# One operand pairing for scores and maxima in an attention and feed-forward kernel on one core

## The chip, the cores and the metric

The kernel runs on one core of a Trainium2 chip. The metric is the device time in microseconds (us) of one execution, as a median over runs. The core's engines each run their own list of instructions and meet by semaphores: TensorE (PE, matmuls; PEld its weight loads), VectorE (DVE), ScalarE (ACT), GpSimd (POOL), and SyncE (SP), which here issues nearly all DMA transfers.

## What is computed

Four batches, eight heads, 576 positions, 64 numbers a head. For each batch and head:

```
scores = 0.125 * q @ k.T                      # 576 x 576
cum    = cumsum(max(s, 0))
scores = where(key > query, -1e9, scores + min(-(cum[query] - cum[key]), 0))
attn   = exp(scores - max(scores));  attn = attn / (sum(attn) + 1e-9)
x      = attn @ v
```

The heads' results, side by side, are x of 576 x 512 for each batch. Two feed-forward blocks follow:

```
h  = relu(x @ w_in)                           # 512 -> 1024
c  = convolution of h over 3 positions, per channel
x  = (h * sigmoid(c)) @ w_out                 # 1024 -> 512
u  = x + ((x.T @ U) @ V).T                    # mixing over positions, rank 32
out = u + relu(u @ w_ch1) @ w_ch2             # 512 -> 2048 -> 512
```

## The kernel before

**Precision.** Most matmuls take float32r operands. A float32 number is split into a rounded high part and a low part (the rest), and products are summed of high with high, high with low and low with high. For the heads, ScalarE's `prepare` rounds k and q (`khh`, `qhl`: 128 partitions, as both halves hold the same 64 rows), and VectorE's `query_low` and `key_low` subtract to get the low parts.

**Scores.** Per head, scores are computed key by query in four chunks (`scores(a, h, c)`, a the batch, h the head, widths 320, 320, 512 and 448 queries). Each piece is two matmuls into one place of PSUM: `khh` (high, high) with `qhl` (high, low), over 128 rows, and `klc` (low of k, two rows of ones, two rows of the cumulative sum) with `qm` (high of q, two rows with the query's negated maximum, two rows of ones), over 68 rows. A bf16 matmul of the identity with a mask adds -1e9 where the key is later. ScalarE takes the exponential (`exponentials`), and `values(a, h, c)` multiplies it with v; a half of v's tile that is all ones gives the sums.

**Maxima.** The maximum must be known before. `max_scores(a, h, r)` computes high times high plus the cumulative sum once more, query by key, in three rounds, from `qm` and `khc` (high of k, two rows of zeros, two rows of the cumulative sum). [...] VectorE reduces (`maxima`, L799) into `neg_max` and splits it into two columns of `max_split`, a tile of 128 columns per group of positions, the others zero (L803, L805). Five matmuls with the identity (`max_transpose`, L1038) turn it into rows of PSUM, and ScalarE copies two of them into `qm` (`max_to_row`, L623).

**Order.** Each engine works through the same list of steps: 8 heads of 5 groups per batch. In group g TensorE does scores (0 and 1 in group 0, 2 in group 1, 3 in group 2), values of chunk g-1, and, for the next head, round g of the maxima (groups 0 to 2) and the transposes (group 4). ScalarE prepares head h+2 in group 2 and copies the next head's row in group 4. VectorE does round g of the maxima in group g, and the low parts of head h+2 at the end of group 2. `khc` and the raw buffer `kq_raw` exist once, the rest twice. In batch 0 there is nothing beside the heads, except that ScalarE and VectorE split the first weights (`weights_high`, `weights_low`, heads 1, 3, 5, 7) and the U and V of the mixing (head 0); TensorE there does twice eight small matmuls a head whose result no one reads (`keep_warm`, L998). Beside batches 1 to 3, the feed-forward block of the batch before is laid into the groups by a list (`PLAN`) made from fixed costs; its items come behind the attention's part of a group, and `then` behind them. The last feed-forward block runs alone (`END`).

**Normalising.** Sums go through GpSimd DMAs (`few`, `spread_out`), VectorE inverts (0.2 us) and multiplies (0.75 us), ScalarE and VectorE split the result (`x_high`, `x_low`).

Of the kernel before, what the change touches and what calls it, by code (L numbers as in the profile page):

```python
# [5 lines left out]
F32 = mybir.dt.float32  # L6
F32R = mybir.dt.float32r
# [5 lines left out]
P = 128  # L13
# [25 lines left out]
def attention_and_ffn_program(nc, kq_t, v, s, w_in, conv_w, w_out, U, V, w_ch1, w_ch2, out_t):  # L39
# [43 lines left out]
    with ExitStack() as ctx:  # L83
# [34 lines left out]
        KROWS = D + 4  # L118
        kq_raw = sb("kq_raw", [P, 2, S], F32)
        k_raw, q_raw = kq_raw[:, 0, :], kq_raw[:, 1, :]  # L120
        khh = [sb(f"khh{i}", [P, S], F32R) for i in range(2)]
        qhl = [sb(f"qhl{i}", [P, S], F32R) for i in range(2)]
        klc = [sb(f"klc{i}", [KROWS, S], F32R) for i in range(2)]
        qm = [sb(f"qm{i}", [KROWS, S], F32R) for i in range(2)]
        khc = sb("khc", [KROWS, S], F32R)
# [29 lines left out]
        raw_in = Count(sem("raw_in"), 32)  # L155
        v_in = [Count(sem(f"v_in{i}"), 32) for i in range(2)]
        side_in = Count(sem("side_in"), 64)
        s_in, first_side, cw_in, uv_in, cum_out = (sem(n) for n in ("s_in", "first_side", "cw_in", "uv_in", "cum_out"))
# [9 lines left out]
        s_ident, s_mask, s_zero, s_rows, s_hid = (sem(n) for n in ("s_ident", "s_mask", "s_zero", "s_rows", "s_hid"))  # L168
# [3 lines left out]
        ql_done = Count(sem("ql_done"), 1, 1)  # L172
        kl_done = Count(sem("kl_done"), 1, 1)
        mm_max = Count(sem("mm_max"), 3, 1)
        red = Count(sem("red"), 5, 1)
        ms_hi = Count(sem("ms_hi"), 1)
        ms_lo = Count(sem("ms_lo"), 1)
# [66 lines left out]
        WEIGHTS_GROUP = 2  # L244
        WEIGHTS_HEADS = [1, 3, 5, 7]
        KEEP_WARM = 8
# [161 lines left out]
        X_SPLIT = {(3, 4): 0, (5, 4): 1, (7, 4): 2}  # L408
# [18 lines left out]
        with nc.Block() as block:  # L427

            @block.sync
            def _(sp):  # L430
                def load(a, h):
                    n = a * H + h
                    ql_done.wait(sp, n - 1)
                    kl_done.wait(sp, n - 1)
                    for half in (0, D):
                        sp.dma_start(kq_raw[half:half + D, :, :], kq_t[source(a, h)]).then_inc(raw_in.sem, 16)

                def load_v(a, h):
                    n, i, c0 = a * H + h, h % 2, D * (h % 2)
                    mm_pv.wait(sp, n - 2)  # L440
# [5 lines left out]
                def side(a, h):  # L446
                    n, i = a * H + h, h % 2
                    prep_hi.wait(sp, n)
# [792 lines left out]
```

## Time and profile before

| | |
|---|---|
| median of 3 runs | 968.08 us (964.08 to 968.49) |
| profiled execution, time | 964.65 us |
| its span | 962.9 us |
| TensorE busy | 911.1 us, 95% |
| weight loads busy | 856.4 us, 89% |
| VectorE busy | 487.5 us, 51% |
| ScalarE busy | 351.8 us, 37% |
| GpSimd busy | 37.7 us, 4% |
| moved by DMA | 159.34 MB |

The busy time of TensorE is modelled from the starts of matmuls, which overlap, so the distance between two starts says more than a duration. The clock that the profile calls granted (PEclk) is a share of 2.4 GHz; 0.5 is 1.2 GHz.

### The profile page before, as it was taken

What the parts mean: (1) busy time and instruction counts of PE and PEld (TensorE: products, weight loads), DVE (VectorE), ACT (ScalarE), POOL (GpSimd) and SP (SyncE); (2) the same over time, 40 slices, a digit from 0 to 9 for tenths busy, and PEclk for the clock granted to TensorE, in tenths of its full rate; (3) what the DMA queues carried; (4) which work ended last, traced back from release to release, by engine and by line L of the source; (5) the groups of instructions that cost most, each with busy time, mean ns of one, the idle gap of its engine ahead of it and who ended that gap; (6) DMA issues with size and microseconds to landing.
All of it is one profiled execution on the core that took longest, in us unless ns stands there. A gap on an engine that the chain in (4) does not pass through costs nothing.

```text
span 962.9 us, 16180 instructions
## 1 busy us (share of the span) xinstructions
PE 911.1 (95%) x6455; PEld 856.4 (89%) x6455; DVE 487.5 (51%) x889; ACT 351.8 (37%) x670; POOL 37.7 (4%) x80
## 2 busy tenths in 40 slices
PE   1999899998999999999999999999999999999998
PEld 1777688977999999988999999989899999999998
DVE  5546779345554882445433784055534690342222
ACT  1445566344333642444232443243422341221111
POOL 2011000000000000001000000000000000000000
PEclk9979999997999999999999999999999999999999
DMA  4667565752664563745545445544655444444441
GB/s 96 155 186 228 158 162 179 235 181 66 218 226 160 175 207 116 250 131 159 191 150 176 150 131 169 175 131 119 206 187 176 173 150 159 175 149 164 176 175 50
DMA packets 70562, 159.34 MB, mean 165 GB/s; under 512 B 31892, under 2 KB 46228, under 8 KB 58200
## 3 DMA queue, kind: packets, MB, share of 16 engines
q1 hardware_dynamic: 68184, 154.66, 51.0%
q0 software_dynamic: 2304, 3.65, 1.3%
q8 instruction: 51, 0.84, 0.3%
q14 instruction: 23, 0.19, 0.1%
HBM read 118.11 MB, written 30.09 MB: 154 GB/s over the span
## 4 chain that ended last, share of the span: by engine, by line
PE 80%; DVE 10%; issue 3%; ACT 3%; SPq 1%; DMA 1%; ACTq 0%; DVEq 0%
PE psum L1101 21%; PE psum L1103 20%; PE psum L1102 20%; PE psum L1078 8%; PE psum L1024 3%; PE psum L1057 2%; PE psum L1055 2%; DVE neg_max L799 2%; PE psum L1038 1%; DVE work L865 1%; PE psum L1029 1%; PE psum L1062 1%; DVE sums L825 1%; DMA klc<-cum_scratch 1%; DVE work L868 1%
## 5 line engine op out<-in xcount | busy, mean ns | idle before, releaser
L1101 PE MATMUL psum<-uu_hl,ring 128*128 128x288 f32 x512 | 156.7, 306 | 6.3 <-DVE r_hl L908 2.1
L1101 PE MATMUL psum<-r_hl,ring 128*128 128x288 f32 x512 | 155.2, 303 | 2.1 <-ACT hid L666 1.1
L1103 PE MATMUL psum<-uu_hl,ring 128*128 128x288 f32 x512 | 152.0, 297 | 0.0
L1102 PE MATMUL psum<-uu_hl,ring 128*128 128x288 f32 x512 | 151.8, 296 | 0.0
L1103 PE MATMUL psum<-r_hl,ring 128*128 128x288 f32 x512 | 151.2, 295 | 0.0
L1102 PE MATMUL psum<-r_hl,ring 128*128 128x288 f32 x512 | 151.1, 295 | 0.0
L799 DVE TENSOR_REDUCE neg_max<-psum 128x1 f32<-128x512 f32 (+4 forms) x165 | 83.5, 539 | 106.7 <-PE psum L1029 100.7
L1078 PE MATMUL psum<-probs,va 128*128 128x320 f32 (+4 forms) x448 | 125.1, 390 | 2.7 <-ACT probs L629 2.7
L908 DVE SCALAR_TENSOR_TENSOR r_hl<-psum,r_hl 128x288 fp32r<-128x288 f32 x128 | 58.5, 457 | 125.0 <-ACT r_hl L712 124.5
L712 ACT ACTIVATE r_hl<-psum 128x288 fp32r<-128x288 f32 x128 | 52.5, 411 | 183.3 <-PE psum L1103 183.2
L1101 PEld LDWEIGHTS psum<-uu_hl,ring 128*128 128x128 f32 x512 | 97.4, 190 | 9.8 <-DVE uu_hl L903 3.7
L629 ACT ACTIVATE probs<-psum 128x320 f32<-128x320 f32 (+2 forms) x128 | 61.4, 501 | 109.3 <-PE psum L1062 84.5
L1101 PEld LDWEIGHTS psum<-r_hl,ring 128*128 128x128 f32 x512 | 96.6, 189 | 4.6 <-ACT hid L666 1.6
L1102 PEld LDWEIGHTS psum<-uu_hl,ring 128*128 128x128 f32 x512 | 97.2, 190 | 0.0
L1102 PEld LDWEIGHTS psum<-r_hl,ring 128*128 128x128 f32 x512 | 96.7, 189 | 0.6
L1103 PEld LDWEIGHTS psum<-uu_hl,ring 128*128 128x128 f32 x512 | 97.0, 190 | 0.0
L1103 PEld LDWEIGHTS psum<-r_hl,ring 128*128 128x128 f32 x512 | 96.5, 189 | 0.0
L920 DVE TENSOR_TENSOR u_acc<-psum,u_acc 128x288 f32<-128x288 f32 x96 | 43.3, 456 | 97.0 <-PE psum L1103 97.0
L1078 PEld LDWEIGHTS psum<-probs,va 128*128 128x128 f32 (+1 forms) x448 | 74.7, 196 | 9.8 <-ACT probs L629 3.4
L1101 PE MATMUL psum<-x_hl,ring 128*128 128x288 f32 x256 | 79.4, 310 | 2.9 <-DVE x_hl L833 2.9
L1055 PE MATMUL psum<-qhl,khh 128*128 128x320 f32 (+4 forms) x224 | 79.5, 373 | 2.7 <-ACT qm L623 2.0
L1101 PE MATMUL psum<-ybuf,ring 128*128 128x288 f32 x256 | 78.0, 305 | 0.0
(102 smaller groups left out, 1684.6 us busy)
## 6 DMA issues: line engine op xcount, KB each, us to landing
ring<-w_scratch SPq DMA_DIRECT2D x72, 1024.0 KB, 4.9
w_scratch<-ring SPq DMA_DIRECT2D x24, 1024.0 KB, 5.5
kq_raw<-in_kq_t SPq DMA_DIRECT2D x70, 288.0 KB, 4.2
stage<-in_w_ch SPq DMA_DIRECT2D x16, 512.0 KB, 4.9
khc<-khh SPq DMA_DIRECT2D x34, 144.0 KB, 2.3
qm<-qhl SPq DMA_DIRECT2D x34, 144.0 KB, 2.5
out_t<-u_acc SPq DMA_DIRECT2D x16, 288.0 KB, 5.8
va<-in_v SPq DMA_DIRECT2D x34, 128.0 KB, 3.8
```

The lines of the kernel that those rows point to most:

```text
L629: act.activation(probs[:, c % 2, 0:WIDTH[c]], psum[:, c % 2, 0:WIDTH[c]], ACT.Exp).then_inc(exps.sem, 1)
L712: act.activation(r_hl[0][:, f, cols(half)], half_at("up", b, unit, f, half), ACT.Relu).then_inc(rh.sem, 1)
L799: dve.tensor_reduce(neg_max[:, t:t + 1], psf[:, at:at + width], AX.X, ALU.max, negate=True)\
L908: dve.scalar_tensor_tensor(out=r_hl[1][:, f, cols(half)], in0=half_at("up", b, unit, f, half), scalar=0.0, in1=r_hl[0][:, f, cols(half)].b ...
L920: dve.tensor_tensor(u_acc[:, d, cols(half)], half_at("down", b, unit, d, half), so_far[:, d, cols(half)], ALU.add)\
L1024: pe.matmul(psf[:, at + j:at + e], qm[i][:, q0:q0 + P], khc[:, j:e], start=bank not in started, stop=False, skip_group_check=True)
L1055: pe.matmul(o, khh[i][:, k0:k0 + P], qhl[i][:, i0:i1], start=(x == 0), stop=False, skip_group_check=True)
L1057: mm = pe.matmul(o, klc[i][:, k0:k0 + P], qm[i][:, i0:i1], start=False, stop=True, skip_group_check=True)
L1078: mm = pe.matmul(psf[:, O0 + i0:O0 + i1], va[i][lo:P, t, :], probs[lo:P, c % 2, at:at + w], start=first, stop=True, skip_group_check=True)
L1101: pe.matmul(o, hi, m_hi, start=start, stop=False)
L1102: pe.matmul(o, hi, m_lo, start=False, stop=False)
L1103: return pe.matmul(o, lo, m_hi, start=False, stop=stop)
```

## The change

The two products of each score piece are put together differently. `kb` holds (low of k, high of k), `qb` (high of q, low of q): over 128 rows they give low times high plus high times low. `kc` holds (high of k, two rows of the cumulative sum, zeros, at partition 96 a row of ones), `qc` (high of q, ones from row 64 to 95, at partition 96 the query's negated maximum). Over 97 rows they give the rest of the score, and over their first 66 rows (`CROWS`) what the maxima need. So `khc` and its copies go. What is copied now is the high part of k and of q, on partitions 0 to 63, by VectorE (`highs`), before it writes the low parts (`lows`).

The maxima are kept in one float32r column per group of positions, the operand of the transposes itself; `max_split` and its two steps go. `kq_raw`, `kc`, `qc` exist twice. Of the cumulative sum, one load a head remains.

The order changes: TensorE does rounds 0 and 1 of the maxima in group 0, each behind a chunk of scores, round 2 in group 1, and the transposes in group 3. ScalarE does the row copy and then `prepare` in group 3. VectorE does rounds 0 and 1 in group 0, round 2 in group 1, and `highs` and `lows` of head h+2 at the end of group 3. `keep_warm` goes. Weights are split at heads 1, 2, 4, 6, U and V at head 2, and steps for heads behind the last are left out.

```diff
-        KROWS = D + 4
-        kq_raw = sb("kq_raw", [P, 2, S], F32)
+        CROWS, KROWS = D + 2, 3 * P // 4 + 1
+        kq_raw = sb("kq_raw", [P, 2, 2, S], F32)
+        kb = [sb(f"kb{i}", [P, S], F32R) for i in range(2)]
+        qb = [sb(f"qb{i}", [P, S], F32R) for i in range(2)]
+        kc = [sb(f"kc{i}", [KROWS, S], F32R) for i in range(2)]
+        qc = [sb(f"qc{i}", [KROWS, S], F32R) for i in range(2)]
-        neg_max = sb("neg_max", [P, 8], F32)
-        max_split = sb("max_split", [P, NT, P], F32R)
+        neg_max = sb("neg_max", [P, 8], F32R)
...
-        WEIGHTS_GROUP = 2
-        WEIGHTS_HEADS = [1, 3, 5, 7]
-        KEEP_WARM = 8
+        WEIGHTS_HEADS = [1, 2, 4, 6]
+        SMALL_AT = (0, 4)
+        UV_AT = (2, 4)
...
-                    sp.dma_start(khc[0:D, :].bitcast(F32), khh[i][0:D, :].bitcast(F32)).then_inc(side_in.sem, 16)
-                    sp.dma_start(qm[i][0:D, :].bitcast(F32), qhl[i][0:D, :].bitcast(F32)).then_inc(side_in.sem, 16)
-                    sp.dma_start(khc[D + 2:D + 4, :].bitcast(F32), cum).then_inc(side_in.sem, 16)
-                    sp.dma_start(klc[i][D + 2:D + 4, :].bitcast(F32), cum).then_inc(side_in.sem, 16)
+                    sp.dma_start(kc[h % 2][D:D + 2, :].bitcast(F32), cum_scratch[sa * H + sh]).then_inc(cum_in.sem, 16)
...
                 def attention_step(a, h, g):
+                    if g == 0:
+                        load(a, h + 3)
                     if g == 2:
-                        side(a, h + 2)
-                    if g == 3:
-                        load(a, h + 3)
+                        load_cum(a, h + 2)
...
-                load_v(0, 0)
-                prep_hi.wait(sp, 0)
-                sp.dma_start(khc[0:D, :].bitcast(F32), khh[0][0:D, :].bitcast(F32)).then_inc(first_side, 16)
-                sp.dma_start(qm[0][0:D, :].bitcast(F32), qhl[0][0:D, :].bitcast(F32)).then_inc(first_side, 16)
-                load(0, 1)
+                load(0, 0)
+                load(0, 1)
+                load_v(0, 0)
+                for h in range(2):
+                    sp.wait_ge(s_rows1 if h else s_rows, 3)
+                    for x, done in enumerate((s_cumh, s_cuml)):
+                        sp.wait_ge(done, 1)
+                        sp.dma_start(kc[h][D + x:D + x + 1, :].bitcast(F32), y_hl[0][h:h + 1, x, :].bitcast(F32))\
+                          .then_inc(first_cum[h], 16)
...
+                copied.wait(pool, 0)
                 for i in range(2):
                     pool.memset(va[i][:, :, D * (1 - i):D * (1 - i) + D], 1.0)
                 pool.memset(uv_stage[:, :, :], 0.0).then_inc(s_zero, 1)
...
@@ ScalarE @@
                 def attention_step(a, h, g):
+                    if g == 3:
+                        max_to_row(a, h + 1)
+                        prepare(a, h + 2)
                     if g == 4:
-                        max_to_row(a, h + 1)
                         evict_head(a, h)
-                    if g == 2:
-                        prepare(a, h + 2)
...
@@ VectorE @@
+                def highs(a, h):
+                    prep_hi.wait(dve, n, 1)
+                    dve.tensor_copy(kc[i][0:D, :], kb[i][0:D, :].bitcast(F32)).then_inc(copied.sem, 1)
+                    prep_hi.wait(dve, n)
+                    dve.tensor_copy(qc[i][0:D, :], qb[i][0:D, :].bitcast(F32)).then_inc(copied.sem, 1)
+
+                def lows(a, h):
+                    copied.wait(dve, n, 1)
+                    dve.tensor_tensor(kb[i][0:D, :], kq_raw[0:D, i, 0, :], kb[i][0:D, :].bitcast(F32), ALU.subtract)\
+                       .then_inc(kl_done.sem, 1)
+                    dve.scalar_tensor_tensor(out=qb[i][D:2 * D, :], in0=kq_raw[D:2 * D, i, 1, :], scalar=SCALE,
+                                             in1=qb[i][D:2 * D, :].bitcast(F32), op0=ALU.mult, op1=ALU.subtract)\
                        .then_inc(ql_done.sem, 1)
...
-                        dve.tensor_copy(max_split[:, :, D], neg_max[:, 0:NT]).then_inc(ms_hi.sem, 1)
-                        dve.tensor_tensor(max_split[:, :, D + 1], neg_max[:, 0:NT], max_split[:, :, D].bitcast(F32),
-                                          ALU.subtract).then_inc(ms_lo.sem, 1)
...
-                    if g <= 2:
-                        maxima(a, h + 1, g)
+                    for r in {0: (0, 1), 1: (2,)}.get(g, ()):
+                        maxima(a, h + 1, r)
...
+                    if g == 3:
+                        highs(a, h + 2)
+                        lows(a, h + 2)
-                    if g == 2:
-                        query_low(a, h + 2)
-                        key_low(a, h + 2)
...
-                            pe.matmul(psf[:, at + j:at + e], qm[i][:, q0:q0 + P], khc[:, j:e],
+                            pe.matmul(psf[:, at + j:at + e], qc[i][0:CROWS, q0:q0 + P], kc[i][0:CROWS, j:e],
...
-                        mt = pe.matmul(psf[:, MX + t * P:MX + t * P + w], max_split[:, t, :], ident_r[:, lo:P],
+                        mt = pe.matmul(psf[0:1, MX + t * P:MX + t * P + w], neg_max[:, t:t + 1], ident_r[:, lo:P],
...
-                def attention_step(a, h, g, beside_nothing=False):
@@ TensorE @@
+                def attention_step(a, h, g):
                     if g == 0:
                         scores(a, h, 0)
+                        max_scores(a, h + 1, 0)
                         scores(a, h, 1)
-                        if beside_nothing:
-                            keep_warm(KEEP_WARM)
-                    if g == 4:
-                        if beside_nothing:
-                            keep_warm(KEEP_WARM)
+                        max_scores(a, h + 1, 1)
+                    if g == 3:
                         max_transpose(a, h + 1)
                     if g >= 1:
                         values(a, h, g - 1)
                     if g in (1, 2):
                         scores(a, h, g + 1)
-                    if g <= 2:
-                        max_scores(a, h + 1, g)
+                    if g == 1:
+                        max_scores(a, h + 1, 2)
```

## Rows read from the trace of the kernel before

**Rows 1.** Windows: length, busy PE, PEld, DVE, ACT, POOL, granted clock, DMA share, GB/s

```profile
16.00:106.60 90.60, 80.50 (x512) 65.25 (x512) 48.53 (x96) 44.16 (x78) 9.10 (x16) 0.94 0.68 174
106.60:296.60 190.00, 177.57 (x1195) 163.57 (x1195) 114.28 (x194) 89.51 (x161) 7.94 (x15) 0.96 0.59 181
296.60:747.00 450.40, 441.11 (x3159) 416.93 (x3158) 229.19 (x426) 168.29 (x326) 15.88 (x30) 1.00 0.52 165
...
57.80:68.00 10.20, 10.20 (x43) 8.46 (x43) 4.64 (x10) 3.23 (x5) 1.56 (x3) 0.51 0.38 97
167.00:170.40 3.40, 3.40 (x13) 3.01 (x13) 3.30 (x7) 0.58 (x2) 1.56 (x3) 0.52 0.48 121
221.60:235.20 13.60, 12.15 (x43) 10.36 (x44) 7.67 (x14) 5.84 (x10) 0.52 (x1) 0.50 0.35 94
```

**Rows 2.** Waits of TensorE, 106 to 300 us: total us, times, longest

```profile
PE psum L1024 <- DVE neg_max L799: 2.9, 3, 1.4
...
PE psum L1055 <- ACT qm L623: 1.1, 1, 1.1
```

**Rows 3.** Timeline of the start: start us, us, instruction

```profile
7.66 0.75 DVE L776 TENSOR_TENSOR ybuf<-x_raw,ybuf 32x576 fp32r<-32x576 f32 x1
...
13.19 0.59 SPq L518 DMA_DIRECT2D klc<-ybuf  x1
...
16.04 0.76 PE L1024 MATMUL psum<-khc,qm 68*128 68x512 f32 x1 [16.04 <-DMA klc<-ybuf]
...
23.61 0.61 PE L1055 MATMUL psum<-qhl,khh 128*128 128x320 f32 x1 [0.93 <-ACT qm L623]
```

**Rows 4.** Timeline of head 5 of batch 0, at full clock

```profile
79.65 0.61 PE L998 MATMUL psum<-key_late,ident_b 128*128 128x128 bf16 x8
...
80.07 0.50 PE L1024 MATMUL psum<-khc,qm 68*128 68x512 f32 x1
...
83.57 0.66 PE L1024 MATMUL psum<-khc,qm 68*128 68x256 f32 x3
...
84.37 1.09 DVE L799 TENSOR_REDUCE neg_max<-psum 128x1 f32<-128x256 f32 x2 [1.11 <-PE psum L1029]
...
84.89 0.67 ACT L618 ACTIVATE qhl<-kq_raw 128x576 fp32r<-128x576 f32 x1
...
85.92 0.74 PE L1038 MATMUL psum<-ident_r,max_split 128*128 128x128 f32 x5 [0.20 <-DVE max_split L805]
...
86.50 1.26 PE L1078 MATMUL psum<-probs,va 128*128 128x256 f32 x6
...
86.70 0.64 ACT L623 ACTIVATE qm<-psum 2x576 fp32r<-2x576 f32 x1 [0.19 <-PE psum L1038]
...
87.69 0.41 PE L1055 MATMUL psum<-qhl,khh 128*128 128x320 f32 x1
```

**Rows 5.** Timeline, other heads of batch 0, and the first of batch 1

```profile
36.67 0.48 DVE L975 CAST u_hl<-hid 128x640 fp32r<-128x640 f32 x1
...
57.39 0.61 PE L1024 MATMUL psum<-khc,qm 68*128 68x512 f32 x1 [1.19 <-DMA klc<-cum_scratch]
...
69.22 0.42 PE L1055 MATMUL psum<-qhl,khh 128*128 128x320 f32 x1
...
106.59 0.41 PE L1055 MATMUL psum<-qhl,khh 128*128 128x320 f32 x1
106.84 0.31 PE L1057 MATMUL psum<-qm,klc 68*128 68x320 f32 x1
106.99 0.31 PE L1055 MATMUL psum<-qhl,khh 128*128 128x320 f32 x1
```

**Rows 6.** Groups by line, whole span: busy us, mean ns, idle before

```profile
L799 DVE TENSOR_REDUCE neg_max<-psum 128x1 f32<-128x512 f32 (+4 forms) x165 | 83.5, 539 | 106.7 <-PE psum L1029 100.7
...
L782 DVE SCALAR_TENSOR_TENSOR qhl<-kq_raw,qhl 64x576 fp32r<-64x576 f32 x34 | 25.7, 756 | 2.8 <-ACT qhl L618 1.8
...
L926 DVE TENSOR_TENSOR ring<-stage,ring 128x1024 fp32r<-128x1024 f32 x24 | 29.2, 1217 | 20.9 <-ACT ring L721 20.9
```

More of the change, by code:

```diff
@@ L431, in load @@
                 def load(a, h):
-                    n = a * H + h
-                    ql_done.wait(sp, n - 1)
-                    kl_done.wait(sp, n - 1)
+                    n, i = a * H + h, h % 2
+                    if n >= B * H:
+                        return
+                    if n >= 2:
+                        ql_done.wait(sp, n - 2)
+                        kl_done.wait(sp, n - 2)
                     for half in (0, D):
-                        sp.dma_start(kq_raw[half:half + D, :, :], kq_t[source(a, h)]).then_inc(raw_in.sem, 16)
+                        sp.dma_start(kq_raw[half:half + D, i, :, :], kq_t[source(a, h)]).then_inc(raw_in[i].sem, 16)
                 def load_v(a, h):
                     n, i, c0 = a * H + h, h % 2, D * (h % 2)
+                    if n >= B * H:
+                        return
                     mm_pv.wait(sp, n - 2)
@@ L546, in _ @@
                     ffn_step(item)
-                side_in.wait(sp, B * H)
-                raw_in.wait(sp, B * H + 2)
-                for c in v_in:
-                    c.wait(sp, B * NPAIR)
+                cum_in.wait(sp, B * H - 3)
+                for c in (*raw_in, *v_in):
+                    c.wait(sp, B * NPAIR - 1)
                 for c in stored:
@@ L575, in _ @@
                 pool.memset(uv_stage[:, :, :], 0.0).then_inc(s_zero, 1)
-                pool.memset(max_split[:, :, :].bitcast(F32), 0.0).then_inc(s_zero, 1)
-                pool.wait_ge(s_uvl, 2)
-                pool.memset(hid[:, :, :], 0.0).then_inc(s_hid, 1)
                 def gather_sums(a, h):
@@ L604, in _ @@
                         spread_few(a, pair)
+                        if (a, pair) == (0, 0):
+                            pool.wait_ge(s_uvl, 2)
+                            pool.memset(hid[:, :, :], 0.0).then_inc(s_hid, 1)
             @block.scalar
@@ L956, in ffn_step @@
                             weights_low(q)
-                query_low(0, 0)
-                key_low(0, 0)
-                for later in (klc[1], qm[1]):
-                    dve.memset(later[D:D + 4, :].bitcast(F32), 1.0).then_inc(s_rows, 1)
-                dve.wait_ge(s_zero, 2)
+                highs(0, 0)
+                highs(0, 1)
+                lows(0, 0)
                 for r in range(len(ROUNDS)):
                     maxima(0, 0, r)
-                query_low(0, 1)
-                key_low(0, 1)
+                lows(0, 1)
                 for h, g in ATT_STEPS:
@@ L993, in _ @@
             def _(pe):
-                def keep_warm(n):
-                    for _ in range(n):
-                        pe.matmul(psum[:, 6, 0:P], ident_b[:, :], key_late[:, 0:P], start=True, stop=True,
-                                  skip_group_check=True)
                 for c in (mm_max, mm_mt, mm_s, mm_pv, mm_wi, mm_wo, mm_t, mm_g, mm_mix, mm_up, mm_dn):
@@ L1004, in _ @@
                 pe.wait_ge(s_mask, 7)
-                pe.wait_ge(s_zero, 2)
+                pe.wait_ge(s_zero, 1)
                 def max_scores(a, h, r):
                     n, i = a * H + h, h % 2
+                    if n >= B * H:
+                        return
                     if r == 0:
-                        side_in.wait(pe, n - 1) if not (isinstance(n, int) and n == 0) else pe.wait_ge(first_side, 96)
+                        pe.wait_ge(first_cum[n], 32) if n < 2 else cum_in.wait(pe, n - 2)
+                        pe.wait_ge(copied.sem, copied.value(n))
                         mrow.wait(pe, n - 1)
```

133 lines of the change are left out of this document (63 added, 70 removed).

## The prediction

> **What bounds the kernel now.** I read the stages first [rows 1]. Between 296.6 and 747 us TensorE shows 441 of 450 us busy; with a feed-forward block beside the second batch (106.6 to 296.6 us) 177.6 of 190; while heads 0 to 7 run alone (16 to 106.6 us) 80.5 of 90.6. The second reading is what ends TensorE's waits beside the second batch [rows 2]: two of the largest are shown, and none is longer than 1.6 us. So from 106.6 us on a saved matmul is saved time, and a freed VectorE or ScalarE is worth only such waits. The third reading is the timeline, where TensorE is not always the bound: the start [rows 3], and the heads with nothing beside them [rows 4, 5]. The fourth is the clock: three stretches, of 10.2, 3.4 and 13.6 us, were granted half (1.2 GHz of 2.4) [rows 1]. The first follows a wait of 1.2 us (the row at 57.39), the second one of 1.4 us [rows 2, 5].
>
> The sum is made against the profiled execution: span 962.9, time 964.65 us. The median shown is 968.08, 3.4 us more; the sum is taken off both.
>
> **The start: -5.2 us.** TensorE began at 16.04 us, when the last of four row copies, issued at 13.19 us behind two operand copies and the second load, had landed, 2.85 us after its issue [rows 3]. The source of these rows was ready at 8.41 us (7.66 + 0.75). Now two row copies for head 0 are issued right behind it, the second near 8.45, so the rows are there at 11.3 us by the same 2.85. The other inputs come sooner: VectorE's two new copies, 0.45 us each (the 640-column cast of 0.48 us in rows 5, scaled to 576), by 9.4; the memset that raises s_zero, behind a wait for the first of them and two memsets of va, near 10.8 (my estimate: 1.3 us for three memsets that are there now too). That is 4.7 us. 0.4 to 0.5 more, because the two tiny VectorE steps on max_split (L803, L805), one waiting for the other, are gone and the transposes are cheaper: 5.2. If the second head's load is late (VectorE rounds it before its first maxima) it may be 3; above 6 I see nothing.
>
> **The first eight heads: -1.3 us.** They took 83.0 us, 23.61 to 106.59 [rows 3, 5]: 37.4 the four from 69.22 to 106.59, 9.34 each, and 45.6 the first four, with a cold clock at first and one slow stretch: from 57.39 to 69.22, 11.8 us, TensorE does what takes 7.6 in a head at full clock (80.07 to 87.69) [rows 4, 5], and waits 1.2 before, so that stretch cost about 5.
> What goes: sixteen keep-warm matmuls a head; eight take 0.42 us (79.65 to 80.07) [rows 4], 0.84 a head; and waits for the copies of khc, like the 1.2 us at 57.39. TensorE's own order, 79.65 to 87.69, is 8.0 us; with scores 0 and 1 in front (0.8) 8.8; without keep-warm and the wait for max_split 7.6.
> What comes in its place is a ring through VectorE. For head h+2 it now does in group 3: copy of k, copy of q, lows of k and q, and only then the next maxima. These wait for ScalarE's prepare, which now stands behind the row copy, which waits for the transposes, which wait for the maxima. Once round, from the first reduction: three reductions 1.44 (83.5 us over 33 heads, less 1.09 for the last two); round 2's matmuls 0.80 (83.57 to 84.37); two reductions 1.1; transposes 0.55; row copy 0.65; prepare 1.24 (two overlapping of 0.67); q's copy 0.5; two lows 1.55 [rows 4, 6]. That makes 7.8 us, just over TensorE's 7.6. On the ring also lie, where TensorE used to cover them, the weights' low parts (1.22 us in heads 1, 2, 4 and 6), invert and normalise (2.9 us in all, at 0.2 and 0.75), and U and V, moved from head 0 to head 2 (two casts and two subtractions, 2.5 us): 10.2 us over eight heads, 1.3 each. A head is thus 9.1 to 9.2, against 9.34: dropping keep-warm and DMA copies buys nearly nothing here. Head 0 gets 10.5, 1.3 for the cold clock (my estimate: it has less to do while it is cold, as the first raw buffer no longer waits). Seven at 9.2 and one at 10.5 make 74.9; one slow stretch like the present one adds 5, and with 1 to 2 us idle a head I take half of a second one, 2: 81.9, and with 0.2 for cheaper transposes in head 0 81.7, against 83.0. Ends: -12 (no slow stretch, half of the 10.2 covered) and +12 (rival A).
>
> **Waits beside the second batch: -4.7 us.** Rounds 0 and 1 of the maxima now stand in group 0, in front of VectorE's feed-forward items, so round 2 in group 1 finds its three reductions done: 2.9 us in three waits. The row is copied a group earlier: the wait of 1.1 us goes [rows 2]. I count 3 of these 4.0. The slow stretch at 167 us came right behind such a wait; with it go 1.7. The slow stretch at 221.6 us stands in the mixing items, which don't change, and stays; it could vanish (-6.8) or grow.
>
> **Transposes: -5 us.** Their stationary operand was 128 columns of max_split, mostly zeros; now it is one column of neg_max, with still 128 columns of the identity moving. Five took 0.58 us to the next start (85.92 to 86.50), 0.116 each; of eight keep-warm matmuls, also 128 moving columns but bf16, each takes at most 0.61/8 = 0.076 [rows 4]. Of the two the new ones are nearer to the second: 0.2 us a head, in 24 heads where TensorE is the bound. Ends: 0 (one column loads like 128) and 7.
> The Trainium skill, page "TensorE: Matmul & The Clock Gate", section "LDWEIGHTS (loading the stationary operand)", says that a weight load lasts by its columns alone, P/1.2 ns: 107 ns for 128, 1 ns for one. By it, as an estimate, this term would be about 7 us rather than 5.
>
> **The tail: -2 us.** In its last head the old kernel still computed maxima and row of a head that does not exist: by the rows of a head, rounds 0 and 1 0.4 us each, round 2 0.5, transposes 0.6 on TensorE.
>
> **At nothing.** For 24 heads, two copies of 0.45 us on VectorE in place of the tiny steps: VectorE is busy 114 of 190 us beside the second batch and half beside the rest [rows 1], so TensorE's matmuls cover them; rival C has the price without cover. A contraction over 97 rows instead of 68: 320 columns take 0.31 us over 68 rows and over 128 [rows 5]. Fewer transfers on SP's queue: hidden behind TensorE after the first stage. The loads of q and k move from group 3 to 0 on SP, ahead of weight loads that TensorE isn't seen waiting for. Maxima between scores: the same matmuls, and as many changes from a mask to an operand.
>
> **Sum:** -5.2 - 1.3 - 4.7 - 5 - 2 = -18.2: 946.5 for the profiled execution, 949.9 for the median. I forecast 949 us: likeliest case, 0.62, its own range 938 to 958.
>
> **Rivals.**
> A, the clock (0.17). Nothing keeps TensorE active in the first stage; the ring leaves it 1.5 us idle a head, and nearly 4 us where U and V stand; so it runs at 1.2 GHz nearly throughout. The slow stretch had a factor of 11.8/7.6 = 1.55 [rows 4, 5]: 7.6 x 1.55 = 11.8 a head, 94 to 95 for eight against 83.0, where the forecast has 81.7. Time: 949 + 13 = 962. For it: waits of 1.2 and 1.4 us were followed by half clock. Against it: the four heads to 106.59, also with waits, kept theirs.
> The Trainium skill's same page, section "Loop structure matters more than you think", says that long waits between matmuls send the clock back to half; it speaks against taking keep-warm out.
> B, better than summed (0.11): no slow stretch in the first stage (-7 of what I put in) and none at 221.6 us (-6.8): 935.
> C, slower (0.05). Between q's copy (group 3) and its first reader (round 0, group 0 of the next head) lies one group, 190/40 = 4.8 us beside the second batch. Row copy, prepare and copies need 2.8 us after the transposes, and VectorE comes to them only behind its feed-forward items. If it is late, TensorE stands at `copied` in each of 24 heads. From 0.76 us a head (18.2/24) it eats the whole gain; at 1.3 us it is +31: 980.
> D, waits only change places (0.05): what rows 2 gave comes back as idle where ScalarE does row copy and prepare together, and one column loads like 128. Start, tail and the slow stretch at 167 us remain: 961.
>
> The range that leaves out 2 in 10: 935 to 962. From no change this kernel's measurement tells 0.5%, 4.8 us: faster is below 963.2. B, D and the likeliest case lie below, of A two thirds; the rest of A and of D's spread is "same": faster 0.87, same 0.07, slower 0.06.
>
> **What would show it.** The first maxima matmul near 11.3 us; heads of the first stage about 9.2 us apart, with VectorE waiting little and round 2 of the maxima waiting for reductions; five transposes in under 0.5 us; no wait for neg_max between 106 and 170 us, full clock at 167; no transpose behind the last head. Wrong would be: most of the stage before 100 us at half clock, TensorE's round 0 waiting for VectorE's copies, transposes as before.

## The result and the profile after

The changed kernel takes 982.59 us, the median of 4 runs (979.89 to 984.31), against 966.92 us for the kernel before beside it: a ratio of 1.018 with a 95% interval of 1.015 to 1.0208. It is slower, and far above the forecast of 949 us and its range. The profiled execution took 979.89 us, with a span of 978.1 us against 962.9.

First, busy time and granted clock in the stages (windows; columns as in [rows 1]): the heads alone, those beside the second batch, and the rest up to 747 us.

```profile
core 0: us, PE busy (x) PEld busy (x) DVE busy (x) ACT busy (x) POOL busy (x), PEclk, DMA share, GB/s
17.40:106.50 89.10, 69.88 (x368) 54.93 (x368) 46.29 (x84) 43.73 (x76) 9.06 (x16) 0.87 0.56 141
106.50:307.00 200.50, 182.67 (x1195) 165.65 (x1195) 118.67 (x197) 90.41 (x162) 8.33 (x15) 0.92 0.51 156
307.00:747.00 440.00, 424.04 (x3036) 399.27 (x3035) 222.60 (x403) 163.78 (x317) 15.82 (x30) 0.99 0.45 148
```

TensorE now misses 17.8 us of 200.5 beside the second batch, where it missed 12.4 of 190 [rows 1], and its mean clock there is 0.92. Then TensorE's waits in the whole span (us in total, times, longest):

```profile
PE psum L1029 <- DMA kc<-cum_scratch: 11.0, 2, 5.7
PE psum L1029 <- DMA kc<-ybuf: 9.9, 1, 9.9
PE psum L1106 <- DVE u_acc L932: 8.0, 8, 1.8
PE psum L1029 <- DVE neg_max L817: 6.6, 6, 3.1
PE psum L1029 <- issue: 6.5, 9, 2.9
PE psum L1106 <- DVE uu_hl L915: 6.5, 6, 2.2
PE psum L1161 <- DVE ybuf L899: 4.9, 3, 2.3
```

The 9.9 us are the start. Three kinds are new or grown: two waits of more than 5 us for the rows of the running sums; nine in front of round 0 of the maxima that the view puts down to "issue"; and waits of the feed-forward for VectorE (u_acc 8.0, uu_hl 6.5 and ybuf 4.9 us, in the kernel before 2.9, 2.0 and 1.4).

To see where the 15.2 us of span went I took the start of each head (its first scores matmul, L1062 here and L1055 before) from the timeline. "Half" is the time in that stage granted 1.2 GHz, added up from the records of the granted clock. It leaves out the beginning. The first record starts at 21.1 us in the changed kernel and at 30.3 before, and until then the matmuls run at the slow pace, though the view counts that time as full clock:

```profile
19.25 0.33 PE L1069 MATMUL psum<-key_late_t,ident_b 128*128 128x128 bf16 x1
21.69 0.23 PE L1069 MATMUL psum<-key_late_t,ident_b 128*128 128x128 bf16 x1
```

So the heads alone have 6.7 us more at half clock than the table says in the kernel before, 3.8 in the changed one, 11.9 in a1, 11.0 in a4, 11.8 in c2 and 4 to 7 in the others; the half clock of c2 there is 15.2 us and that of c1 22.1. All versions stand in one table, each from one profiled execution; the experiments that made them follow.

| us | start | heads alone (half) | 8 heads, batch 1 (half) | batch 2 | 7 heads, batch 3 | rest | span |
|---|---|---|---|---|---|---|---|
| before | 23.6 | 83.0 (10.2) | 190.0 (17.1) | 225.2 | 192.4 | 248.7 | 962.9 |
| **after** | 17.4 | 89.1 (23.9) | 200.5 (30.7) | 229.5 | 194.8 | 246.8 | 978.1 |
| a1 keep-warm | 17.5 | 94.3 (20.5) | 200.1 (30.7) | 229.5 | 194.7 | 246.8 | 982.9 |
| a2 order on SP | 17.5 | 77.4 (10.2) | 199.3 (27.3) | 229.5 | 194.7 | 246.9 | 965.3 |
| a3 copies early | 17.5 | 85.6 (20.5) | 185.9 (10.2) | 223.5 | 190.2 | 246.8 | 949.5 |
| a4 before, no keep-warm | 23.7 | 84.5 (13.7) | 192.7 (23.9) | 225.1 | 192.4 | 248.6 | 967.0 |
| b1 = a2 and a3 | 17.3 | 81.8 (20.5) | 187.1 (17.1) | 223.4 | 190.2 | 246.8 | 946.6 |
| b2 = b1, keep-warm | 17.4 | 80.0 (13.7) | 186.4 (6.8) | 223.4 | 190.2 | 246.8 | 944.2 |
| b3 ScalarE's casts early | 17.4 | 87.4 (27.3) | 193.8 (17.1) | 229.5 | 194.8 | 246.8 | 969.7 |
| b4 only load of q, k | 17.5 | 85.6 (27.3) | 192.9 (10.2) | 229.6 | 194.7 | 246.9 | 967.2 |
| c1 copies early from batch 1 | 17.5 | 81.6 (17.1) | 189.5 (20.5) | 223.4 | 190.1 | 246.9 | 949.0 |
| c2 = c1, keep-warm | 17.4 | 82.0 (3.4) | 187.0 (13.7) | 223.4 | 190.2 | 246.9 | 946.9 |
| c3 = c1, U and V in head 0 | 17.5 | 91.1 (30.7) | 185.6 (6.8) | 223.5 | 190.2 | 246.8 | 954.7 |

After against before: start -6.2, heads alone +6.1, batch 1 +10.5, batch 2 +4.3, batch 3 +2.4, rest -1.9. The gains came where they were forecast; every stage between them lost. Of the heads alone the first took 3.8 us less (8.7 for 12.5) and the other seven 10.0 more (80.5 for 70.5).

The heads alone. The timeline of SP's queue and of TensorE around head 6 shows the second of the long waits:

```profile
75.36 0.34 SPq L490 DMA_DIRECT2D w_scratch<-ring  x1
75.74 0.44 SPq L484 DMA_DIRECT2D stage<-in_w_out  x1
76.27 2.08 SPq L439 DMA_DIRECT2D kq_raw<-in_kq_t  x2
78.89 0.24 SPq L457 DMA_DIRECT2D kc<-cum_scratch  x1
...
86.97 0.79 PE L1029 MATMUL psum<-kc,qc 66*128 66x512 f32 x1 [5.39 <-DMA kc<-cum_scratch]
```

A transfer of 4.5 KB is issued at 78.89 us and its reader runs at 86.97, 8.1 us later. Issued just ahead of it were a store of 1 MB, a load of 512 KB and the load of q and k (two of 288 KB). One head earlier, with only a load of q and k ahead of it, issued 4.3 us before, the same transfer was issued at 69.57 and round 0 at 72.65 did not wait for it. The Trainium skill, page "DMA: Bandwidth & Descriptors", section "Queues, rings and completion order", says that each DMA engine consumes what one issuing engine gave it in ring order; these rows agree: the small transfer is late by what stands ahead of it, not by its own size. In the kernel before the rows went ahead of these three.

A third long wait stands in head 3, behind VectorE's work on U and V; half clock runs there from 55.3 to 62.1 us, and the head takes 14.4 us:

```profile
56.71 1.06 PE L1029 MATMUL psum<-kc,qc 66*128 66x256 f32 x3 [3.08 <-DVE neg_max L817]
```

Beside the second batch. The timeline of VectorE, with TensorE's round 0 of the maxima, in head 3:

```profile
162.44 0.82 DVE L880 SCALAR_TENSOR_TENSOR work<-hid,cw,work 128x576 f32<-128x576 f32 x1
163.18 0.75 DVE L892 TENSOR_TENSOR ybuf<-work,ybuf 128x576 fp32r<-128x576 f32 x1
163.85 0.45 DVE L793 CAST kc<-kb 64x576 fp32r<-64x576 f32 x1
164.22 0.45 DVE L795 CAST qc<-qb 64x576 fp32r<-64x576 f32 x1
164.59 0.74 DVE L802 TENSOR_TENSOR kb<-kq_raw,kb 64x576 fp32r<-64x576 f32 x1
165.36 0.76 DVE L804 SCALAR_TENSOR_TENSOR qb<-kq_raw,qb 64x576 fp32r<-64x576 f32 x1
166.15 0.21 DVE L825 RECIPROCAL few<-few 128x9 f32<-128x9 f32 x1
166.28 0.70 DVE L887 SCALAR_TENSOR_TENSOR work<-work,hid 128x576 f32<-128x576 f32 x1
...
164.76 0.77 PE L1029 MATMUL psum<-kc,qc 66*128 66x512 f32 x1 [2.85 <-issue]
```

The cast of q (L795) ends at 164.67 and round 0 starts at 164.76. So "issue" is the wait at `copied`: VectorE reached the copies only behind its feed-forward items. (It writes these high parts in 0.45 us each, onto partitions 0 to 63, to which the kernel before took them by DMA from partitions 0 to 63: an engine could have done it there too.) From that stall on the clock is half (164.5 to 171.3 us). Behind the copies feed-forward work comes late too. Two heads earlier VectorE did its four operations from 125.63 to 127.90 and then L887, whose input ScalarE (L684) had ready at 126.82, 1.1 us before; that this delay is one of those that reach TensorE as waits for ybuf or u_acc was not traced:

```profile
126.14 0.68 ACT L684 ACTIVATE work<-work 128x576 f32<-128x576 f32 x1
...
127.93 0.76 DVE L887 SCALAR_TENSOR_TENSOR work<-work,hid 128x576 f32<-128x576 f32 x1
```

### The profile page after: what moved, and what is told of

Its sections match the earlier page's. It is cut to its first block, busy times and chain, and to the rows that moved or that the text cites. A ratio compares the mean times of both kernels' runs of the same rounds, so it can differ in the third digit from the quotient of the medians.

```text
span 978.1 us, 15722 instructions
## 1 busy us (share of the span) xinstructions
PE 907.4 (93%) x6312; PEld 847.6 (87%) x6312; DVE 491.6 (50%) x876; ACT 350.9 (36%) x665; POOL 39.5 (4%) x82
## 4 chain that ended last, share of the span: by engine, by line
PE 76%; DVE 14%; ACT 4%; issue 3%; DMA 2%; SPq 1%; DVEq 0%; ACTq 0%
PE psum L1106 20%; PE psum L1108 19%; PE psum L1107 19%; PE psum L1085 7%; PE psum L1029 3%; PE psum L1062 2%; PE psum L1064 2%; DVE qb L804 2%; DVE kb L802 1%; DVE neg_max L817 1%; DVE work L877 1%; DMA kc<-cum_scratch 1%; DVE work L880 1%; PE psum L1069 1%; DVE work L875 1%
## 5 line engine op out<-in xcount | busy, mean ns | idle before, releaser
L1106 PEld LDWEIGHTS psum<-uu_hl,ring 128*128 128x128 f32 x512 | 97.3, 190 | 13.4 <-DVE uu_hl L915 8.3
L817 DVE TENSOR_REDUCE neg_max<-psum 128x1 fp32r<-128x512 f32 (+4 forms) x160 | 79.3, 538 | 48.8 <-PE psum L1034 46.7
L1085 PEld LDWEIGHTS psum<-probs,va 128*128 128x128 f32 (+1 forms) x448 | 76.4, 199 | 12.4 <-ACT probs L638 5.3
L1062 PE MATMUL psum<-qb,kb 128*128 128x320 f32 (+4 forms) x224 | 86.0, 399 | 0.9 <-DVE qb L804 0.9
L1029 PE MATMUL psum<-kc,qc 66*128 66x512 f32 (+2 forms) x192 | 55.0, 372 | 34.1 <-DMA kc<-cum_scratch 11.0
```

What stands on the lines that cost most here:

```text
L817: dve.tensor_reduce(neg_max[:, t:t + 1], psf[:, at:at + width], AX.X, ALU.max, negate=True)\
L1029: pe.matmul(psf[:, at + j:at + e], qc[i][0:CROWS, q0:q0 + P], kc[i][0:CROWS, j:e], start=bank not in started, stop=False, skip_group_check ...
L1062: pe.matmul(o, kb[i][:, k0:k0 + P], qb[i][:, i0:i1], start=(x == 0), stop=False, skip_group_check=True)
L1085: mm = pe.matmul(psf[:, O0 + i0:O0 + i1], va[i][lo:P, t, :], probs[lo:P, c % 2, at:at + w], start=first, stop=True, skip_group_check=True)
L1106: pe.matmul(o, hi, m_hi, start=start, stop=False)
```

## The experiments

Each kernel was timed beside the kernel before on the same chip; the ratio is to that kernel. The changed kernel has 1.018.

**a1, keep-warm put back.** Tests rival A.

```diff
+    def keep_warm(n):
+        for _ in range(n):
+            pe.matmul(psum[:, 6, 0:P], ident_b[:, :], key_late[:, 0:P], start=True, stop=True, skip_group_check=True)
     if g == 0:
         scores(a, h, 0)
+        if beside_nothing: keep_warm(8)
         max_scores(a, h + 1, 0)
...
     if g == 3:
+        if beside_nothing: keep_warm(8)
         max_transpose(a, h + 1)
```

> The changed kernel with the sixteen keep-warm matmuls a head put back in the first eight heads (eight behind scores 0, eight ahead of the transposes). Clock theory (the time is lost because nothing keeps TensorE's clock up, 61 us at half clock against 27 before): the slow stretches of the first stage go, about 12 us faster, 970 us. Queue theory (the time is lost where the small cumulative-sum load stands behind big transfers, two waits of 5.7 and 5.4 us, and slow stretches only follow these waits): eight matmuls of 0.4 us don't fill a wait of 5 us, so the slow stretches behind the waits stay, within 3 us of 982.6.

Measured: 983.42 us, ratio 1.0211 (1.0181 to 1.024). The heads alone got slower (94.3), with 20.5 us at half clock instead of 23.9. All of that is in the first head, 13.5 us for 8.7: it ran 11.9 us at half clock before the first record, where the changed kernel ran 3.8. The other seven took 80.8 us for 80.5. So the time is within 3 us of the changed kernel, as was expected if the transfers are the cause. The loss isn't the clock for want of unread matmuls: eight of them run right in front of round 0, and then TensorE stands still all the same, up to 5.5 us in one wait for the rows.

**a2, SP's transfers in the old order.** The load of q and k in group 3, the store and the raw weights behind the rows' load, the small loads at the start.

```diff
-    if g == 0:
-        load(a, h + 3)
     if g == 2:
         load_cum(a, h + 2)
+    if g == 3:
+        load(a, h + 3)
...
-    if (h, g) == SMALL_AT:
-        load_small()
-    if g == 4 and h in WEIGHTS_HEADS[:-1]:
-        store_block(WEIGHTS_HEADS.index(h))
-        load_raw(WEIGHTS_HEADS.index(h) + 2)
+    if g == 2 and h - 1 in WEIGHTS_HEADS[:-1]:
+        store_block(WEIGHTS_HEADS.index(h - 1))
+        load_raw(WEIGHTS_HEADS.index(h - 1) + 2)
```

> The changed kernel with another order on SyncE only: loads of q and k back in group 3, store and load of weights behind the cumulative-sum load of group 2 of the next head instead of in front of it, the small loads (taps, U, V) issued at the start. Queue theory: both waits of TensorE for that load go (11 us) and with them two slow stretches of 6.8 us (3 us each): 16 to 17 us faster, 966 us. Clock theory: the waits go, but idle TensorE still loses the clock: 11 us faster or less, 972 us and above, with as many slow stretches. Copies theory (VectorE's copies and ring are the loss): a few us at most, 978.

Measured: 968.55 us, ratio 1.0057 (1.0037 to 1.0077), 1.2% less than the changed kernel; the heads alone 77.4 instead of 89.1 us, all else within 1.2. No wait for the rows is left. The gain is between the 16 us expected if the late rows are the cause and the 11 or less if idle TensorE loses the clock anyway. The timeline at the same place, where the view now names no DMA:

```profile
74.15 0.26 SPq L457 DMA_DIRECT2D kc<-cum_scratch  x1
74.46 0.35 SPq L490 DMA_DIRECT2D w_scratch<-ring  x1
74.85 0.43 SPq L484 DMA_DIRECT2D stage<-in_w_out  x1
75.41 2.04 SPq L439 DMA_DIRECT2D kq_raw<-in_kq_t  x2
...
77.23 0.47 PE L1028 MATMUL psum<-kc,qc 66*128 66x512 f32 x1 [0.39 <-issue]
```

**a3, casts, copies and lows back in group 2.** Group 2 is where the kernel before had ScalarE's casts and VectorE's lows.

```diff
     if g == 3:
         max_to_row(a, h + 1)
-        prepare(a, h + 2)
...
+    if g == 2:
+        prepare(a, h + 2)
...
-    if g == 3:
+    if g == 2:
         highs(a, h + 2)
         lows(a, h + 2)
```

> The changed kernel with ScalarE's prepare and VectorE's copies and low parts back in group 2. Copies theory: TensorE's waits ahead of round 0 of the maxima (0.8, 1.4, 3.2 and 0.5 us beside the second batch, 0.4 to 0.5 in five heads of the first stage) go, and with the one of 3.2 us the slow stretch at 164 us (3.4 us): 10 us faster, 972. Queue theory: only these 5 to 7 us, no change in the first stage's long waits: 977.

Measured: 952.22 us, ratio 0.9888 (0.9862 to 0.9914): one edit turns 1.8% slower into 1.1% faster. That is some 28 us, where at most 10 had been expected. Nearly all of it comes from where a feed-forward block runs beside: -14.6, -6.0 and -4.6 us in batches 1 to 3, with 10.2 us at half clock in batch 1 instead of 30.7. Up to 10 of the 14.6 us in batch 1 can thus be the clock; in batches 2 and 3 at most 3.4 us in each were at half clock. TensorE's waits in this kernel, whole span:

```profile
PE psum L1030 <- DMA kc<-cum_scratch: 11.1, 2, 6.3
...
PE psum L1107 <- DVE uu_hl L916: 4.2, 4, 1.7
...
PE psum L1162 <- DVE ybuf L900: 1.4, 2, 1.1
...
PE psum L1107 <- DVE u_acc L933: 0.8, 3, 0.5
```

The u_acc waits went from 8.0 to 0.8 us, ybuf from 4.9 to 1.4, and the view lists no wait for issue. The two waits for the rows stayed, so they are a cause of their own.

**a4, the kernel before without keep-warm.** One part of the change alone.

```diff
-    attention_step(0, h, g, beside_nothing=True)
+    attention_step(0, h, g)
```

> The kernel before with keep-warm alone taken out. Clock theory: slow stretches in the first stage become longer and more, 8 to 12 us slower than before (about 976). Otherwise: 0.84 us a head saved, up to 7 us faster, 960 to 967, with slow stretches as before.

Measured: 971.24 us, ratio 1.0117 (1.0075 to 1.0159). In that kernel the unread matmuls do pay, though the seven executions scatter from 968.45 to 980.27 us, and the loss lies between the two expectations (976, and 967 or less). The profiled execution was near the fastest: of its 4.1 us of span, 1.5 are in the heads alone and 2.7 in batch 1, with 7.8 us (24.7 for 16.9, beginning included) and 6.8 us more at half clock.

**b1, a2 and a3 together.**

> The changed kernel with both edits at once: SP's transfers in the old order around the rows' load, and ScalarE's casts with VectorE's four operations back in group 2. If the two causes are apart from each other (the transfers act on the heads alone, 89.1 us down to 77.4; the copies on everything beside the feed-forward, 952.2 for the whole) the time is 952 - 10 = 942 us, between 937 and 945, ratio to the kernel before about 0.977; the heads alone take 74 to 76 us. If they are one cause (the load of the rows was late and the copies only stood in for it) the time is 950 to 953, and the heads alone stay near 85.

Measured: 950.85 us, ratio 0.9836 (0.9799 to 0.9873); the kernel before had 967.56 beside it, more than the 963.93 of a1 to a4, so the ratios are what compares: 0.5% under a3, where 1.1% were expected, and the two intervals overlap. So what SP's order is worth once the copies are early (1.2% with them late, a2) is not clear of noise. The waits for the rows are gone, and the heads alone take 81.8 us, not 74 to 76. There (up to 110 us) TensorE waits for other things, first of all for ScalarE:

```profile
PE psum L1062 <- ACT qc L631: 7.0, 6, 3.2
PE psum L1029 <- DVE neg_max L817: 4.2, 2, 2.3
PE psum L1085 <- ACT probs L637: 4.1, 6, 1.4
```

These three waits are for ScalarE and VectorE, and 20.5 us there were at half clock, the beginning not counted.

**b2, b1 with keep-warm.**

> The same with the sixteen unread matmuls of a head put back into the eight heads alone. With the stalls gone, the theory of the clock gets its second chance: if unread matmuls hold the clock up there, as taking them out of the kernel before cost 7 us, this gains 3 to 6 us on the version without them (935 to 939). If the ring through VectorE holds the pace, they lie in TensorE's gaps and change nothing: 939 to 944. If TensorE is the bound of these heads after all, they cost 8 x 0.84 = 6.7 us: 946 to 950.

Measured: 947.03 us, ratio 0.9806 (0.9759 to 0.9852). It lies in the range expected if the unread matmuls cost 6.7 us, but that range was worked out from 942 for b1, which measured 950.85. Half clock fell by 6.0 us in the heads alone (26.6 to 20.6, beginning included). It fell by 10.3 in batch 1 too, where no unread matmul stands. The intervals of b1 and b2 overlap for the most part.

**b3, only ScalarE's casts early.** `prepare` back in group 2, `highs` and `lows` left in group 3.

> The changed kernel with only ScalarE's two casts moved back to group 2; VectorE's copies and lows stay at the end of group 3. Theory 1, VectorE's place is the cause: beside the feed-forward VectorE waited for these casts only 0.3 us in 190, so nothing changes there, the wait for the copy of q in front of round 0 stays, and only the ring of the heads alone gets shorter by the row copy and the casts: 975 to 981 us. Theory 2, ScalarE's place is the cause (row copy and casts, 1.9 us in one piece, hold up the evictions of the feed-forward behind them, and those hold up VectorE): nearly all of the 30 us comes back, 952 to 957.

Measured: 972.24 us, ratio 1.0054 (1.0031 to 1.0077): between the two theories. Batches 2 and 3 did not move at all (229.5 and 194.8), so moving ScalarE's casts alone gives back nothing there, and the price (6.0 and 4.6 us, a3) goes only when VectorE's four operations move with them. Beside batch 1 6.7 of 14.6 us came back, with 17.1 us at half clock instead of 30.7.

**b4, only the load of q and k back in group 3.**

> The changed kernel with only the load of q and k back in group 3, behind the load of the rows; the store and the raw weights (1.5 MB) still go ahead of the next rows, in group 4, and the small loads stay in head 0. If the order of q and k against the rows was the cause of the late rows, both waits of 5.7 us go and the time is that of all transfers reordered, 967 to 970. If the 1.5 MB ahead of the rows are the cause, the wait near 87 us stays and only that near 40 us shrinks: 976 to 980.

Measured: 971.57 us, ratio 1.0045 (1.0019 to 1.007), within noise of a2's: in the total, moving this load does as much as moving all. The store and the raw weights (1.5 MB) are still issued ahead of the rows, at 74.09 and 74.48 us for 79.30, and round 0 at 83.42 doesn't wait, so they alone are not what made the rows late. The small loads are still in head 0, but the rows are now issued ahead of q and k, and wait less:

```profile
36.66 0.28 SPq L457 DMA_DIRECT2D kc<-cum_scratch  x1
37.04 1.11 SPq L439 DMA_DIRECT2D kq_raw<-in_kq_t  x2
38.15 0.29 PEld L1029 LDWEIGHTS psum<-kc,qc 66*128 66x128 f32 x1 [2.08 <-DMA kc<-cum_scratch]
38.15 0.79 PE L1029 MATMUL psum<-kc,qc 66*128 66x512 f32 x1 [1.82 <-DMA kc<-cum_scratch]
```

The waits for the rows fell from 11.0 to 1.8 us. But only 3.5 us of the gain are in the heads alone; 7.6 are beside batch 1, where this kernel has the changed kernel's waits for VectorE (issue 4.4, ybuf 4.8 us) and 10.2 us at half clock instead of 30.7. Which stall is followed by half clock, and for how long, is not a function of that stall alone, and how much of b4's gain the load itself gave in each stage stays open.

**c1, early copies from batch 1 on only**, on top of a2.

```diff
+    alone = isinstance(a, int) and a == 0
     if g == 3:
         max_to_row(a, h + 1)
-        prepare(a, h + 2)
+        if alone: prepare(a, h + 2)
...
+    if g == 2 and not alone:
+        prepare(a, h + 2)
...
-    if g == 3:
+    if g == (3 if first else 2):
         highs(a, h + 2)
         lows(a, h + 2)
```

> SP's transfers in the old order; ScalarE's casts and VectorE's four operations in group 2 from the second batch on, and in group 3, where the change put them, for the heads alone. If the order of SP pays only in the heads alone and the place of the copies only beside the feed-forward, the stages add up: 17.5 + 77.4 (as with the transfers reordered) + 186 + 223.5 + 190.2 + 246.8 = 941.4 us of span, 942.5 of time, 5 us under the version with both edits everywhere. If the 77.4 was luck of the clock (10.2 us at half clock there, 20.5 in the others), the heads alone take 80 to 84 and the time is 946 to 950, the same as that version.

Measured: 948.62 us, ratio 0.9815 (0.9779 to 0.9851), the same as b1. The heads alone took 81.6 us, not a2's 77.4, though up to head 7 they run the same code. So 77.4 was in part luck of the clock (14.5 us at half there, 22.1 here, beginning included). That is what had been expected if it was luck. In the heads alone the place of the copies makes no difference that can be told from this spread.

**c2, c1 with keep-warm.**

> The same with sixteen unread matmuls a head in the heads alone. If they hold the clock up (the version with both edits went from 950.9 to 947.0 with them, 20.5 us at half clock in those heads to 13.7) the heads take 76 to 80 us and the time is 938 to 944; if that difference was the spread between executions, 942 to 950, no different from the version without them.

Measured: 946.57 us, ratio 0.9803 (0.9773 to 0.9834). The expectation that this is only spread (942 to 950) held. The heads alone took 82.0 us, as c1 did, in two parts. The first head took 13.4 us for 9.3, as it ran 11.8 us at half clock before the first record (5.0 in c1) and did sixteen matmuls more. The other seven took 68.6 us for 72.3, with 3.4 us at half clock for 17.1. TensorE's busy time there, from the windows of c1 and c2:

```profile
17.50:99.10 81.60, 69.35 (x369) 54.58 (x369) 46.68 (x86) 43.98 (x76) 9.08 (x16) 0.90 0.62 152
```

```profile
17.40:99.40 82.00, 73.11 (x497) 59.83 (x497) 46.23 (x84) 44.26 (x76) 9.08 (x16) 0.98 0.60 149
```

**c3, c1 with U and V in head 0.** `UV_AT = (0, 4)` for `(2, 4)`.

> The first version of this call with the work on U and V back in head 0, where the kernel before had it, instead of head 2. On the ring through VectorE of the heads alone it costs 2.5 us in either place: no change to the version it is compared with, within 2 us. If its wait for a late load of U and V (in head 0 they have just been asked for) stops VectorE, it is 3 to 6 us slower; if the stall of 3.1 us before the maxima of head 4 is a stall of head 2 moved, it is 2 to 4 us faster, with one stretch at half clock less.

Measured: 954.96 us, ratio 0.9871 (0.9822 to 0.9919), 0.6% over c1, with intervals that overlap. In the profiled execution VectorE did the work on U and V of head 0 without waiting for the loads, and the long head moved with it: head 1 took 13.9 us and head 3 9.3, for 8.1 and 14.2 in c1. The 2.5 us of work thus cost 5 to 6 us in either place. What made c3 slower none of the three expected: in head 4 VectorE waited for another transfer, two of 144 KB that the queue of POOL issues (from 58.11 us; their reader ran 9.9 us later):

```profile
68.05 0.76 DVE L834 TENSOR_TENSOR x_raw<-x_raw,spread_out 128x576 f32<-128x576 f32 x1 [7.61 <-DMA spread_out<-few_scratch]
...
70.12 1.06 PE L1032 MATMUL psum<-kc,qc 66*128 66x256 f32 x3 [8.54 <-DVE neg_max L820]
```

SP had issued a store, raw weights and q and k from 56.30 to 59.28 us. That these held it up is only argued, from their place. In c1 the same two were issued from 52.92 on and had landed by 60.20, when VectorE came to it without waiting.

## Why the prediction was wrong, point by point

**The start (-5.2):** right in kind, -6.2, a little beyond the 6 above which the prediction saw nothing. The first maxima matmul stands at 9.88 us instead of the 11.3 worked out, as the first two row copies were issued at 6.68 and 7.39 us, not up to 8.45. The first scores stand at 17.37. From maxima to scores it is 7.5 us against 7.6 before, so the further 0.4 to 0.5 us of the sum didn't come.

**The first eight heads (-1.3):** wrong, +6.1. The length of the ring was about right: undisturbed heads take 8.1 us (26.1 to 34.2 and 63.6 to 71.7), for 7.8 worked out; that the ring and not TensorE sets these 8.1 isn't shown. The step that failed is "the loads of q and k move from group 3 to 0 on SP, ahead of weight loads that TensorE isn't seen waiting for", put down at nothing. What mattered is what they move ahead of that is small: the row of running sums, issued in group 2 and read three groups later. a2 and b4 show it: the waits of 11.0 us fall to none and to 1.8, and the time by 1.2% and 1.3%. Their price hangs on the rest, though: with the copies early the same edit gives 0.5%, not clear of noise (b1 against a3).

**Waits beside the second batch (-4.7):** the waits named did go, neg_max in front of round 2 from 2.9 to 0.5 us and the wait for the row wholly. Waits of 5.0 (issue, none before), 4.9 (ybuf, 1.4 before) and 2.0 us (probs, 0.9 before) took their place, and half clock rose from 17.1 to 30.7 us.

**At nothing, the copies.** This is the step that cost most. "TensorE's matmuls cover them" was argued from VectorE's busy share (114 of 190 us), but a share doesn't say when: at the end of group 3 four operations, 2.3 us in one piece, stand between two feed-forward items and one group ahead of their first reader. In group 2 the same four cost nothing that can be seen: a3 is 2.9% faster than the changed kernel (0.9888 against 1.018), about 28 us.

**Rival C**, given 0.05, was nearly the outcome, 980 us against 982.59, but its mechanism was a part only. It had TensorE wait at `copied` in each of 24 heads; it waited there in a handful of them, 5.0 us in batch 1 and not once in batches 2 and 3. The rest of the 28 us shows as waits for feed-forward work of VectorE (u_acc, ybuf), which the same edit takes away, and as half clock, 30.7 us less of it in a3. That in group 2 VectorE has the slack because the order of the feed-forward items was planned with that work there is my reading; it wasn't tried.

**Rival A**, the clock for want of keep-warm (962): the half clock is real, 65.2 us from the first scores on against 34.0, the beginning included, and at half speed up to 16 us of loss. But most of it is a consequence. Putting keep-warm back won nothing (a1), while taking either stall away lowered it (a2, a3). Eight unread matmuls of 0.4 us ahead of a wait of more than 5 us don't fill it. The rule of the Trainium skill weighed there ("TensorE: Matmul & The Clock Gate", "Loop structure matters more than you think"), that long waits send the clock back, held for the waits of 5.65, 5.39 and 2.85 us, each of which ended at half clock; that it speaks against taking keep-warm out held in the kernel before (a4, +1.2%) and not in the changed one.

**Transposes (-5):** right in the changed kernel: the first starts at 69.27 and the values behind them at 69.65, 0.38 us for five, against 0.58 [rows 4], 0.2 a head. The load of the stationary operand fell from a median of 192 ns (L1038, before) to 82 ns (L1045) a matmul: fewer columns do load faster, but not in 1 ns. The 7 us given there as the estimate by the rule don't follow from the figures beside it: five times 106 ns in 24 heads is 12.7 us.

```profile
69.27 0.54 PE L1045 MATMUL psum<-ident_r,neg_max 128*1 128x128 f32 x5
...
69.65 2.12 PE L1085 MATMUL psum<-probs,va 128*128 128x192 f32 x10
```

Without the stalls the total fits: batches 2 and 3 (15 heads) are 1.8 and 2.2 us shorter in b1 than before, 4.0 us, for 3.0 worked out; which part of that the transposes are isn't shown.

**The tail (-2):** right, -1.9.

The forecast's sum is thus that of a version with two edits of the change undone, b1 or c1: 950.85 and 948.62 us. Stage by stage b1 is -6.3 (start), -1.2 (heads alone), -2.9 (batch 1), -4.0 (batches 2 and 3) and -1.9 us (rest), where the forecast comes to -5.2, -1.3, -6.3 (4.7 and 1.6 for the transposes), -3.0 and -2.2: beside batch 1 it is half of what was forecast, so part of the agreement is luck. The best kernels measured, b2 and c2 (ratios 0.9806 and 0.9803), are 1.9% to 2.0% under the kernel before.

**Open:** whether keep-warm still pays there (b2 against b1 and c2 against c1 are each 0.1% to 0.3% lower by ratio, inside the intervals), and whether it would if it were left out of the first head, where c2 lost 4.1 us; how to place the work on U and V so that the maxima don't wait for it; why ScalarE's place counts beside batch 1 and not after; and the part "maxima between scores" alone, which wasn't tried.

## What to carry to other kernels

Before an issue is moved at no cost, list what is small and urgent behind it on the same queue, with its deadline: here 4.5 KB took 8 us behind 2 MB that nobody needed yet. A busy share of 60% doesn't hide new work on an in-order engine; look at the gap in which it is to stand, what it delays and who reads it next, and try it a group earlier before giving it up. And when a change has removed its gain, undo its side edits one by one: undoing two reorderings here turned 1.8% slower into 1.6% faster.

## What the runs showed of the hardware

- Waits of 5.65, 5.39 and 2.85 us (ended at 40.40, 86.97 and 164.76) ended inside stretches at half clock of 6.8 us each (38.2 to 45.0, 86.0 to 92.8, 164.5 to 171.3), so that each cost more than its length; and the same kernel code in the same stage (a2 and c1 up to head 7) had 10.2 and 17.1 us at half clock by the records and took 77.4 and 81.6 us. With stalls about, one profile of such a stage is good to about 4 us only.
- In the heads alone, the beginning included, unread matmuls went with less half clock in three pairs (b1 to b2 26.6 to 20.6 us, c1 to c2 22.1 to 15.2, a4 to before 24.7 to 16.9) and with more in one (the changed kernel to a1, 27.7 to 32.4). The time moved by -0.3%, -0.1%, -1.2% and +0.3%, of which only the third is clear of noise. One profile of each stands behind the clock figures.
- TensorE ran at the slow pace from its first matmul (9.88 us) to the first record of the clock (21.1 us in the changed kernel, 29 to 30 in a1, c2 and the kernel before, 34.7 in a4), which the view counts as full clock.
- A transfer of 4.5 KB had landed within 1.5 us of its issue with the big loads behind it (b4, 36.66 to 38.15 us), and took 8.1 us with 2 MB ahead of it.
- A weight load of 128 columns took 192 ns in float32 (L1038), one of a single column 82 ns (L1045) and one of 128 columns in bf16 98 ns (L1034), all at the median.
